# Hash planes on VectorE, v loaded later, and fourteen matmuls of a zeroed block at the start of an attention and MoE kernel

## The diff under test

Three things are done differently at the start. The planes of both signs are one product on VectorE of `proj` (broadcast over eight blocks of 32 columns) with a plane of signs, which GpSimd has filled with 0, -1 and 1; their rounding and their low part follow on VectorE, ahead of `k_lo`. The load of v is issued behind the copies of the first operand set. And TensorE does fourteen matmuls of a zeroed block into a bank that is not yet in use. The six passes of `bit_sums` come in another order, for all pairs, each with its own wait.

```diff
+WARM = 14
-            plane = sb("plane", [P, 2, P], F32, att)
+            plane = sb("plane", [P, 8, 32], F32, att)
+            plane_sign = rec_wide[:, 0:2 * P].rearrange("p (a c) -> p a c", a=8)
@@ sync
             sp.dma_start(bit_tab[:], bit_rows).then_inc(bits_in, 16)
-            load_v(0)
             sp.wait_ge(k_rounded, 1)
             move(k_himask[0][0:D, :], k_hi[0:D, :], 0)
             move(k_hilo[0][0:D, :], k_hi[0:D, :], 0)
             sp.wait_ge(k_prepared, 1)
             move(k_hilo[0][D:P, :], k_lo[0:D, :], 0)
+            load_v(0)
             sp.wait_ge(q_prepared, 1)
             load_k(1)
@@ gpsimd
-            gp.memset(plane[:], 0.0).then_inc(plane_step, 1)
+            gp.memset(plane_sign, 0.0).then_inc(sign_step, 1)
...
-            gp.wait_ge(bits_in, 32)
-            gp.wait_ge(plane_step, 1)
             for s in range(2):
-                if s == 1:
-                    gp.wait_ge(plane_step, 5)
-                own = own_half(s)
-                source = proj_raw[own, D:D + BITS].unsqueeze(1).to_broadcast([D, 2, BITS])
-                for sign, first in ((-1.0, 32 * s), (1.0, 32 * s + BITS)):
-                    both = plane[own].rearrange("p a c -> p (a c)")
-                    sides = [both[:, first + side * 192:first + side * 192 + BITS] for side in range(2)]
-                    for side in range(2):
-                        gp.tensor_scalar(sides[side], source[:, side, :], sign, 1.0, ALU.mult, ALU.mult).then_inc(plane_step, 1)
-            gp.wait_ge(plane_step, 9)
-            round_to(plane_hi[:], plane[:]).then_inc(plane_step, 1)
-            gp.wait_ge(plane_step, 10)
-            gp.tensor_tensor(plane_lo[:], plane[:], f32(plane_hi[:]), ALU.subtract).then_inc(plane_done, 1)
-            gp.wait_ge(plane_done, 1)
+                gp.wait_ge(sign_step, 1 + 2 * s)
+                for sign, first in ((-1.0, 0), (1.0, BITS)):
+                    gp.memset(plane_sign[own_half(s), s:s + 7:6, first:first + BITS], sign).then_inc(sign_step, 1)
+            gp.wait_ge(sign_step, 5)
@@ vector
+            dve.memset(f32(pt_hi[:, 0, :]), 0.0).then_inc(blank_set, 1)
...
+            dve.wait_ge(bits_in, 32)
+            dve.wait_ge(sign_step, 5)
+            dve.tensor_tensor(plane[:], proj_raw[:, D:D + 32].unsqueeze(1).to_broadcast([P, 8, 32]), plane_sign,
+                              ALU.mult).then_inc(plane_built, 1)
+            dve.wait_ge(plane_built, 1)
+            dve.tensor_copy(plane_hi[:].rearrange("p a c -> p (a c)"), plane[:].rearrange("p a c -> p (a c)")).then_inc(plane_hi_done, 1)
+            dve.wait_ge(plane_hi_done, 1)
+            dve.tensor_tensor(plane_lo[:].rearrange("p a c -> p (a c)"), plane[:].rearrange("p a c -> p (a c)"),
+                              f32(plane_hi[:]).rearrange("p a c -> p (a c)"), ALU.subtract).then_inc(plane_lo_done, 1)
             dve.wait_ge(k_rounded, 1)
             dve.tensor_tensor(k_lo[:], k_raw[:], f32(k_hi[:]), ALU.subtract).then_inc(k_prepared, 1)
-            dve.wait_ge(bits_in, 32)
@@ tensor
-                passes = ((plane_hi, 0, q_hi, None), (plane_lo, 0, q_hi, None), (plane_hi, 1, k_hi, None),
-                          (plane_lo, 1, k_hi, None), (plane_hi, 0, q_lo, q_prepared), (plane_hi, 1, k_lo, k_prepared))
-                pe.wait_ge(q_rounded, i + 1)
-                pe.wait_ge(k_rounded, i + 1)
+                passes = ((plane_hi, 0, q_hi, q_rounded), (plane_hi, 1, k_hi, k_rounded), (plane_hi, 0, q_lo, q_prepared),
+                          (plane_lo, 0, q_hi, q_rounded), (plane_lo, 1, k_hi, k_rounded), (plane_hi, 1, k_lo, k_prepared))
                 for m, (plane_part, side, source, ready) in enumerate(passes):
-                    if ready is not None:
-                        pe.wait_ge(ready, i + 1)
+                    pe.wait_ge(ready, i + 1)
+                    if i == 0 and m == 3:
+                        pe.wait_ge(plane_lo_done, 1)
...
-            pe.wait_ge(plane_done, 1)
+            pe.wait_ge(blank_set, 1)
+            for _ in range(WARM):
+                pe.matmul(bank[:, PV, 0:HQ], pt_hi[:, 0, 0:P], pt_hi[:, 0, :], start=True, stop=True)
+            pe.wait_ge(plane_hi_done, 1)
             bit_sums(0)
```

More of the change, by code:

```diff
@@ L212, in build @@
         masks_zeroed = sem("masks_zeroed")
-        plane_step = sem("plane_step")
-        plane_done = sem("plane_done")
+        sign_step = sem("sign_step")
+        plane_built = sem("plane_built")
+        plane_hi_done = sem("plane_hi_done")
+        plane_lo_done = sem("plane_lo_done")
         low_step = sem("low_step")
@@ L278, in build @@
         minus_half_set = sem("minus_half_set")
+        blank_set = sem("blank_set")
         SMALL = 7
```

## The program it belongs to

```python
q_bits = (np.einsum('bhsd,dk->bhsk', q, proj) > 0)      # proj: 64 x 6
k_bits = (np.einsum('bhsd,dk->bhsk', k, proj) > 0)
q_bucket, k_bucket = np.sum(q_bits * powers, -1), np.sum(k_bits * powers, -1)
mask = q_bucket[:, :, :, None] == k_bucket[:, :, None, :]
scores = np.where(mask, scale * np.matmul(q, k.transpose(0, 1, 3, 2)), -1e9)
attn = np.exp(scores - scores.max(-1)); attn = attn / (attn.sum(-1) + 1e-9)
out = np.matmul(attn, v)
# then: out -> sum over 4 experts of p_e * relu(x @ w1[e]) @ w2[e]
#       -> h = x @ w_in; softmax gate, layer norm; @ w_out
```

## Baseline

| | before |
|---|---|
| median of three runs | 909.55 us (909.25 to 909.84) |
| profiled execution, its own time | 908.57 us |
| its span in the profile | 906.6 us |
| TensorE (PE) busy | 887.6 us, 98% of the span |
| weight loads (PEld) | 762.9 us, 84% |
| VectorE (DVE) / ScalarE (ACT) / GpSimd (POOL) | 375.9 / 283.1 / 371.0 us |
| chain that ended last | PE 95%, DVE 2%, issue 2%, ACT 1%, POOL 1% |

### Profiler output for the unedited kernel

How to read it: one execution, slowest core, us unless ns; L and a number is a source line. 1 busy time by engine, 2 the same in 40 slices (tenths; PEclk the granted TensorE clock), 3 DMA queues, 4 the chain that set the end, 5 groups by cost and what they waited for, 6 DMA issues and landing times.

```text
span 906.6 us, 12938 instructions
## 1 busy us (share of the span) xinstructions
PE 887.6 (98%) x4416; PEld 762.9 (84%) x4416; DVE 375.9 (41%) x731; ACT 283.1 (31%) x585; POOL 371.0 (41%) x371
## 2 busy tenths in 40 slices
PE   4999999999999999999999999999999999999998
PEld 3999999999888888888888888888888888788886
DVE  4988898889412121212121211212121213755563
ACT  3888888888311111111010101011111111223222
POOL 4487655663572046602066401167220397411110
PEclk9999999999999999999999999999999999999999
DMA  8666668753340002100012100012100021000001
GB/s 242 170 186 165 186 182 214 196 131 90 91 186 0 0 23 93 70 0 0 0 46 93 46 0 0 0 69 80 36 0 0 0 84 55 12 24 23 12 23 47
DMA packets 25641, 65.22 MB, mean 72 GB/s; under 512 B 5536, under 2 KB 7712, under 8 KB 25480
## 3 DMA queue, kind: packets, MB, share of 16 engines
q1 hardware_dynamic: 23304, 59.12, 22.3%
q10 hardware_dynamic: 2304, 5.70, 2.5%
HBM read 36.80 MB, written 3.31 MB: 44 GB/s over the span
## 4 chain that ended last, share of the span: by engine, by line
PE 95%; DVE 2%; issue 2%; ACT 1%; POOL 1%; SPq 0%; DMA 0%; DVEq 0%; ACTq 0%; POOLq 0%
PE bank L1060 10%; PE bank L1073 10%; PE bank L1062 10%; PE bank L1075 10%; PE bank L1061 10%; PE bank L1074 10%; PE bank L1018 8%; PE bank L995 7%; PE bank L1006 7%; PE bank L1121 2%; PE bank L1123 2%; PE bank L1122 2%; PE bank L979 2%; PE bank L1093 2%; PE bank L1095 2%; PE bank L1094 2%
## 5 line engine op out<-in xcount | busy, mean ns | idle before, releaser
L892 DVE SCALAR_TENSOR_TENSOR g_lo<-bank,g_hi 128x512 fp32r<-128x512 f32 x96 | 66.4, 691 | 344.3 <-ACT g_hi L732 344.3
L732 ACT ACTIVATE g_hi<-bank 128x512 fp32r<-128x512 f32 x96 | 57.4, 598 | 456.9 <-PE bank L1062 456.9
L564 POOL TENSOR_TENSOR y_acc<-y_acc,y_part 128x512 f32<-128x512 f32 x48 | 60.9, 1306 | 270.0 <-DVE y_part L898 270.0
L829 DVE TENSOR_TENSOR pt_lo<-bank,pt_hi 128x384 fp32r<-128x384 f32 x192 | 97.3, 549 | 2.3 <-ACT pt_hi L668 2.3
L822 DVE TENSOR_SCALAR_CACHE_REDUCE masked<-bank 128x768 f32<-128x768 f32 x96 | 91.6, 956 | 15.2 <-PE bank L995 8.8
L659 ACT ACTIVATE prob<-masked,row_min 128x768 f32<-128x768 f32 x96 | 90.1, 939 | 9.4 <-issue 5.4
L668 ACT ACTIVATE pt_hi<-bank 128x384 fp32r<-128x384 f32 x192 | 84.1, 491 | 27.4 <-PE bank L1006 27.4
L1006 PE MATMUL bank<-ident,prob 128*128 128x128 f32 x576 | 79.3, 272 | 1.3 <-DVE pt_lo L829 1.1
L1060 PE MATMUL bank<-x_hi,wa_hi 128*128 x192 | 74.8, 390 | 0.0
L1062 PE MATMUL bank<-x_hi,wa_lo 128*128 x192 | 74.7, 389 | 0.0
L1073 PE MATMUL bank<-g_hi,wa_hi 128*128 128x512 f32 x192 | 74.7, 389 | 0.0
(11 more groups left out here) (137 smaller groups left out, 1675.1 us busy)
## 6 DMA issues: line engine op xcount, KB each, us to landing
w_raw<-weights_in SPq DMA_DIRECT2D x40, 512.0 KB, 3.3
q_hihi<-q_hi SPq DMA_DIRECT2D x30, 192.0 KB, 4.3
k_raw<-k_t SPq DMA_DIRECT2D x8, 384.0 KB, 5.3
v_raw<-v_in SPq DMA_DIRECT2D x8, 384.0 KB, 5.0
k_himask<-k_hi SPq DMA_DIRECT2D x16, 192.0 KB, 4.7
k_hilo<-k_hi SPq DMA_DIRECT2D x16, 192.0 KB, 4.7
k_hilo<-k_lo SPq DMA_DIRECT2D x16, 192.0 KB, 4.9
rec_wide<-rec_rows SPq DMA_DIRECT2D x16, 192.0 KB, 3.3
```

The costliest lines, as they stand in the source:

```text
L829: dve.tensor_tensor(pt_lo[:, m % PT, :], turned(m), f32(pt_hi[:, m % PT, :]), ALU.subtract).then_inc(pt_lo_done, 1)
```

## On the chip

New time over old: 1.0015, so close to no change.

The changed kernel takes 910.86 us in the median (909.46 to 911.98, 20 runs), the kernel before 909.74 us (908.13 to 910.47, 20 runs). The medians lie 1.1 us apart. The ratio of all runs is 1.0015, with a 95% interval of 1.0009 to 1.0021: slower by 1.4 us, with an interval of 0.8 to 1.9. It is a loss of about 0.15%, but a loss, although the start became much faster.

A forecast was written before the change was run, and what follows sets the result against it. It took q_lo of the second pair, held by operand copies, as the bound: 27.3 + 1.4 = 28.7 us plus the delay, against 28.5 us, so 0.2 to 1.2 us lost; predicted 910.2 us, range 907.8 to 911.7.

The forecast's parts named there:

- Its mechanism: Second hash sums: in-order TensorE needs q_lo of the second pair, so 4.8 us won at the start is spent waiting.
- two terms: Second pair: GpSimd starting 0.5 to 1 us later, and 1.4 us of passes after q_lo where 0.7 us were left.
- The faster start: First hash sums: planes from VectorE and dummy matmuls end them near 8.5 us instead of 13.3, 4.8 us won there.
- the delay of GpSimd's start: Second pair: v's 384 KB among the copies, at about 390 GB/s or less, starts GpSimd 0.5 to 1 us later.
- its worst case: v's 384 KB at 204 GB/s, 1.9 us, all on the q_lo path: 2.1 us lost, 911.7 us; chance of slower 0.2.
- The matmuls behind q_lo: Second hash sums: q_lo in the third pass leaves 4 passes of 0.35 us, 1.4 us, where before 0.7 us were left.
- The rival: Start to 28 us: dummy matmuls and fallen granted clock cost the time; posed in the experiments, no chance given.

## Looking back

### Why the prediction was right

It forecast 910.2 us, a small loss, and 910.86 us was measured, on the side it forecast and within its range. Its mechanism was right; the sizes of two terms were too small, and that the sum still came out is in part luck.

**The faster start is real and does not reach the end.** The prediction put the end of the first hash sums at 8.5 us instead of 13.3; it came at 9.0. But the second hash sums ended at 31.5 us instead of 28.5. Between the two TensorE was idle for 7.7 us instead of 3.4 (3.4 and 3.0 us of it for copies of operands, 0.5 us for q_lo of the second pair) and took 2.9 us longer for the same matmuls, some of them at half pace. The main cause of the outcome is this wall: GpSimd prepares the second pair of heads only when the operand copies of the first have landed, takes 6.1 us, and TensorE, which goes through its work in a fixed order, cannot finish the second hash sums without q_lo. Shown by taking the wait away: with the load of v back in its old place the changed kernel takes 908.60 us, and with room of their own for the split q and k of the second pair besides, so that GpSimd waits for no copies, 906.36 us. The same room in the kernel before gives nothing (909.44 us, against 909.57 us without it on the same chip), as is to be expected where TensorE didn't wait for q_lo (done at 27.28 us, taken up at 27.66).

**What moves the second hash sums moves the end, by nearly as much.** In the two kernels and in five that differ from one of them in one point the end of these sums lies between 28.5 and 31.5 us, and the rest of the span is the same within 0.7 us, a little shorter where they end late:

| kernel | second hash sums end | span | rest |
|---|---|---|---|
| before | 28.52 | 906.6 | 878.1 |
| before, v loaded later | 29.71 | 907.6 | 877.9 |
| before, own room for the second pair | 30.30 | 908.0 | 877.7 |
| changed | 31.47 | 908.9 | 877.4 |
| changed, v loaded early again | 29.11 | 906.8 | 877.7 |
| changed, no dummy matmuls | 30.55 | 908.1 | 877.5 |
| changed, old order of passes | 30.05 | 907.8 | 877.8 |

In the changed kernel with v early and own room for the second pair the sums end at 26.3 us and the span is 905.4 us: of the 2.8 us won there against v early alone, 1.4 us are given back later. Most of that is two waits of TensorE which the kernel without own room doesn't have, 0.25 us at 162.6 us for q_lo and 1.01 us at 232.9 us for a low part of the probabilities from VectorE.

**Two terms make it slower.** The first is v: its load had used DMA time that little else wanted (249 GB/s between 4.4 and 6.0 us, 6 GB/s after the change), and now stands among the copies. With v put back alone GpSimd starts at 21.2 instead of 23.6 us, and the kernel takes 908.60 us, which is no longer slower than before (ratio 0.9996, interval 0.9987 to 1.0004). The second is the order of the six passes of the hash sums, which leaves eight matmuls instead of four behind the wait for q_lo: 1.7 instead of 1.0 us in the trace. With the old order alone the kernel takes 909.40 us, ratio 1.0001 (0.9993 to 1.0010).

**What was mis-sized.** The prediction put the delay of GpSimd's start at 0.5 to 1 us, from v's 384 KB at 390 GB/s; it was 1.4 to 2.5 us in the four profiled kernels that load v late. At the 249 GB/s of v's old place the same bytes are 1.6 us, at the 204 GB/s of the copies 1.9 us (estimates), so the slower rate that the prediction kept for its worst case was the nearer one; what makes up the rest of the 2.5 us is not shown. The matmuls behind q_lo were put at 1.4 us and took 1.7. And its own terms, 0.2 us for the matmuls behind q_lo and a delay of 0.5 to 1, add up to 0.7 to 1.2 us, where it wrote 0.2 to 1.2. In the profiled executions the second hash sums ended 3.0 us later.

**Where luck came in.** The prediction reckoned its delay from one profiled execution of the kernel before and added it to the median of three runs, 909.55 us. But that execution took 908.57 us, less than the median of the three and of 20 runs (909.74 us). Against it the changed kernel's median is 2.3 us longer, about twice the most that was forecast; against the median of the 20 runs it is 1.1 us longer, as forecast. The delay that was taken too small and the execution that was quicker than usual nearly cancel. What makes the usual execution before longer isn't shown, as only one was profiled; the kernel before with own room for the second pair points to the pace of TensorE. Its profiled execution took 909.90 us, ran the first scores at half pace, and its second hash sums ended at 30.3 us, with no wait for q_lo.

**The rival fell.** The rival was that the dummy matmuls and the lower clock behind them cost the time. The granted clock did fall after the change, to 0.57 between 24 and 28 us, and TensorE ran parts of 12 to 28 us at half pace. But without the dummy matmuls the granted clock stays at 1.00 in all stretches up to 32 us and the scores from 12.8 us on go at full pace (0.17 us a matmul), and the kernel takes 910.47 us all the same, while with v put back the clock is 0.59 from 12 to 16 us, and the loss is gone. The slow matmuls stand where TensorE would otherwise have waited: without the dummy matmuls it waits 2.2 us for q_lo instead of 0.5.

### What to carry to other kernels

A faster beginning is worth what the first wall behind it lets through: look for the first wait whose end the change cannot move (here operand copies, then one engine's preparation of the next block), and set the gain against the slack there, before counting any of it. A load that seems to be issued too early may be filling DMA time that is otherwise empty; moved in among other transfers, it pushes them back, here by 1.4 to 2.5 us for 384 KB. Where the gain or loss is near the spread of single executions, see first whether the one that was profiled is a usual one. And where an in-order engine waits for an operand, put the work that doesn't need it ahead of that wait, not behind (1.0 instead of 1.7 us behind it here).

### What the runs showed of the hardware

**Half pace under a granted clock of 1.00.** The kernel before ran its first hash sums at 0.32 us a matmul of 384 columns from start to start (two in 0.64 us), and the second ones at 0.17 us (twelve in 2.08 us); the stretch of the slow ones shows a granted clock of 1.00. It isn't only TensorE's first work: in the kernel before with own tiles for the second pair TensorE had worked for 4.2 us, was idle for 2.6 us and then ran the scores at 0.32 us, and the stretch reads 1.00 too:

```profile
16.00:20.00 4.00, 4.00 (x12) 3.57 (x13) 1.93 (x4) 1.26 (x3) 3.64 (x4) 1.00 1.02 223
```

So the pace of the matmuls tells which of the two levels, 1.2 or 2.4 GHz, it was; the clock's row did not here, though it fell to 0.57 for the same pace in the changed kernel. The Trainium skill, "TensorE: Matmul & The Clock Gate", section "Wait — 56ns, not 53.3ns?", gives start to start as the columns over the clock, with 2.5 ns on top at the higher level: an estimate of 320 and 163 ns for 384 columns; the trace agrees with its 0.32 us and lies some 6% above with its 0.17 us. The same page, section "Seeing it yourself", warns that clock events in a profile have been unreliable; this trace agrees.

**The pace after an idle stretch differs between executions.** After some 2.3 us of idle TensorE the kernel before went on at full pace (four matmuls of scores in 0.96 us); the same kernel with own tiles for the second pair, after 2.6 us, went on at half pace for 5.6 us:

```profile
15.60 0.96 PE bank L995 x4
```

```profile
15.83 5.56 PE bank L1005 x16
```

The medians of the two kernels don't differ (909.57 and 909.44 us), the two profiled executions do (908.57 and 909.90 us).

**VectorE beside GpSimd.** With v put back, GpSimd split v while VectorE made k_lo, which took 1.77 us; with v late GpSimd had hardly anything to do there, and it took 1.04 us (the last line, from the changed kernel):

```profile
7.35 1.06 POOL L485 TENSOR_TENSOR v_hilo<-v_raw,v_hilo 128x384 fp32r<-128x384 f32 x1
7.45 1.77 DVE L805 TENSOR_TENSOR k_lo<-k_raw,k_hi 128x768 fp32r<-128x768 f32 x1
```

```profile
6.60 1.04 DVE L805 TENSOR_TENSOR k_lo<-k_raw,k_hi 128x768 fp32r<-128x768 f32 x1
```

The Trainium skill, "SBUF — State Buffer", section "SBUF: two separate sides", says that VectorE operations with two inputs in SBUF and GpSimd operations that read it lock each other out of a shared port; the two durations agree with that in direction: 0.73 us longer, where GpSimd's operation ran on for 0.96 us beside it.
